# First attention group in halves, early weight splits four steps later, one wait less, last block stored in halves

**Profiler page.** The page is one execution under the profiler, slowest core; times in us unless marked ns, Lnnn a source line. Parts: engine busy times, 40 slices in busy tenths (PEclk is TensorE's granted clock), DMA queues, the critical chain, the costliest instruction groups (busy, mean ns, idle before and its releaser), DMA issues.

```text
span 504.0 us, 7183 instructions
## 1 busy us (share of the span) xinstructions
PE 493.1 (98%) x2678; PEld 436.6 (87%) x2678; DVE 211.2 (42%) x528; ACT 175.6 (35%) x365; POOL 155.1 (31%) x163
## 2 busy tenths in 40 slices
PE   6899999999999999999999999999999999999997
PEld 5789999999999989999888998888888888888885
DVE  5777776776766327754222232121131131211312
ACT  4788766776675432112441231100100110110010
POOL 3644542633331589503105057960000000000000
PEclk9799999999999999999999999999999999999999
DMA  7554323432211234200202023410020000200002
GB/s 235 175 200 139 98 94 86 157 107 85 84 45 48 78 96 126 69 1 16 63 0 84 1 64 103 128 62 1 0 84 1 0 1 0 82 3 0 1 0 83
DMA packets 19189, 34.03 MB, mean 68 GB/s; under 512 B 2256, under 2 KB 4560, under 8 KB 19152
## 3 DMA queue, kind: packets, MB, share of 16 engines
q1 hardware_dynamic: 19008, 33.55, 21.4%
q10 hardware_dynamic: 144, 0.00, 0.0%
HBM read 30.39 MB, written 3.15 MB: 67 GB/s over the span
## 4 chain that ended last, share of the span: by engine, by line
PE 91%; DMA 2%; DVE 2%; POOL 2%; ACT 1%; issue 1%; SPq 0%; DVEq 0%; ACTq 0%
PE bank L966 24%; PE bank L967 24%; PE bank L968 24%; PE bank L1039 7%; PE bank L1005 3%; PE bank L981 2%; PE bank L982 2%; PE bank L1047 2%; PE bank L1021 1%; PE bank L1205 1%; DMA stage<-w_in 1%; DMA stage<-w_sp 1%; DVE q_st L778 1%; POOL wsp_lo L542 1%; DMA par_i<-params 1%
## 5 line engine op out<-in xcount | busy, mean ns | idle before, releaser
L955 DVE SCALAR_TENSOR_TENSOR hch_lo<-bank,hch_hi 128x512 fp32r<-128x512 f32 x36 | 24.9, 691 | 153.8 <-ACT hch_hi L737 153.8
L737 ACT ACTIVATE hch_hi<-bank 128x512 fp32r<-128x512 f32 x36 | 21.5, 598 | 169.0 <-PE bank L968 169.0
L617 ACT ACTIVATE probs<-masked,small 128x288 f32<-128x288 f32 (+1 forms) x96 | 49.0, 511 | 33.6 <-DVE small L789 32.8
L968 PE MATMUL bank<-up_hi,wc_lo 128*128 128x512 f32 x144 | 56.0, 389 | 0.0
L967 PE MATMUL bank<-up_lo,wc_hi 128*128 128x512 f32 x144 | 56.0, 389 | 0.0
L967 PE MATMUL bank<-hch_lo,wc_hi 128*128 128x512 f32 x144 | 56.0, 389 | 0.0
L966 PE MATMUL bank<-up_hi,wc_hi 128*128 128x512 f32 x144 | 56.0, 389 | 0.0
L966 PE MATMUL bank<-hch_hi,wc_hi 128*128 128x512 f32 x144 | 56.0, 389 | 0.0
L968 PE MATMUL bank<-hch_hi,wc_lo 128*128 128x512 f32 x144 | 56.0, 389 | 0.0
L789 DVE CUSTOM_DVE_ANT_0 masked<-bank,masks 128x288 f32<-128x288 f32 (+1 forms) x96 | 40.7, 427 | 32.3 <-PE bank L982 29.5
L520 POOL TENSOR_TENSOR k_lo<-k_raw,k_hi 128x512 fp32r<-128x512 f32 x24 | 30.7, 1279 | 69.8 <-ACT k_hi L585 69.8
(11 more groups left out here) (123 smaller groups left out, 1029.0 us busy)
## 6 DMA issues: line engine op xcount, KB each, us to landing
k_raw<-kT SPq DMA_DIRECT2D x24, 256.0 KB, 2.9
q_raw<-qT SPq DMA_DIRECT2D x24, 256.0 KB, 3.0
stage<-w_c SPq DMA_DIRECT2D x24, 256.0 KB, 2.7
v_sl<-vL SPq DMA_DIRECT2D x12, 264.0 KB, 2.9
outT<-out_sb SPq DMA_DIRECT2D x12, 256.0 KB, 2.6
stage<-w_sp SPq DMA_DIRECT2D x12, 192.0 KB, 2.6
stage<-w_in SPq DMA_DIRECT2D x8, 256.0 KB, 3.3
stage<-w_out SPq DMA_DIRECT2D x4, 256.0 KB, 3.1
```

The lines of the kernel that those rows point to most:

```text
L617: act.activation(probs[:, n % N_PROB, 0:w], masked[:, n % N_MASKED, 0:w], ACT.Exp, bias=least[:, n % 8:n % 8 + 1], scale=-1.0).then_inc(ex ...
L737: act.activation(hch_hi[:, u[2] % N_HCH, :], bank[:, :], ACT.Relu).then_inc(hi_ready, 1)
L955: dve.scalar_tensor_tensor(out=hch_lo[:, f % N_HCH, :], in0=bank[:, :], scalar=0.0, in1=hch_hi[:, f % N_HCH, :], op0=ALU.max, op1=ALU.subt ...
L968: return pe.matmul(out, a_lo, b_hi, start=False, stop=last, skip_group_check=skip)
```

**Starting point.**

- median of 3 runs: 505.64 us (505.5 to 505.75)
- span of the profiled execution: 504.0 us
- TensorE matmul busy: 493.1 us, 98%
- TensorE weight load busy: 436.6 us, 87%
- VectorE busy: 211.2 us, 42%
- ScalarE busy: 175.6 us, 35%
- GpSimd busy: 155.1 us, 31%
- chain that ended last: 91% TensorE

**Reference program.**

```python
# q, k, v: (2, 8, 768, 64); n_sink 4, window 128
scores = scale * q @ k.T                       # kept: key < n_sink, or 0 <= row - key < window
a = exp(scores - max); a = a / (sum(a) + 1e-9)
x = (a @ v) as (2, 768, 512)
h = relu(x @ w_in)                             # w_in (512, 1024)
u, v = h[..., :512], h[..., 512:]
v_n = (v - mean) / sqrt(var + 1e-6)            # over the last axis
x = (u * (w_spatial @ v_n + b_spatial)) @ w_out
h = relu(x.T @ w_tok1) @ w_tok2                # tokens 768 -> 256 -> 768
u = x + h.T
out = u + relu(u @ w_ch1) @ w_ch2              # channels 512 -> 1536 -> 512
```

**Patch.** Five things are changed. The keys and queries of group 0 are loaded and split in two halves of two heads each, with semaphores of their own for the first halves; the first query half is issued from the ScalarE queue. The matmuls on ones are 6 instead of 14. The early weight pieces are split four steps later, at steps 6, 10 and so on, their loads are issued later in the order of loads, and the first dense units wait for each row of the weights instead of for all four. The first spatial unit no longer waits for the release of all banks of the first stage. The last 128x512 block of the output is added and stored in two halves.

```diff
-N_IDLE = 14
+N_IDLE = 6
...
             def load_qk(g):
                 if g >= 2:
-                    sp.wait_ge(k_ready, g - 1)
+                    sp.wait_ge(k_ready, g)
...
-                    if 5 <= g + 1 < EARLY:
-                        stage_in(g + 1)
+                    if 3 <= g - 2 < EARLY:
+                        stage_in(g - 2)
...
-            load_qk(0)
+            sp.dma_start(k_raw[:, 0, 0:256], kT[0, :, 0:256]).then_inc(s_first_k, 16)
+            sp.dma_start(k_raw[:, 0, 256:512], kT[0, :, 256:512]).then_inc(s_k[0], 16)
+            sp.dma_start(q_raw[:, 0, 256:512], qT[0, :, 256:512]).then_inc(s_q[0], 16)
             load_qk(1)
             load_v(0)
             load_sink_keys(0)
             load_qk(2)
-            for n in range(3):
-                stage_in(n)
+            stage_in(0)
             load_v(1)
             load_qk(3)
-            stage_in(3)
+            stage_in(1)
+            stage_in(2)
             load_sink_values(0)
-            stage_in(4)
...
+            c, d = LAST_BLOCK
+            for half in range(2):
+                cols = slice(256 * half, 256 * half + 256)
+                sp.wait_ge(out_ready, c * KT + d + 1 + half)
+                sp.dma_start(outT[P * d:P * d + P, CHUNK * c + 256 * half:CHUNK * c + 256 * half + 256],
+                             out_sb[:, d, cols]).then_inc(s_last[half], 16)
...
+            def k_first(half):                      # GpSimd
+                hs = slice(2 * half, 2 * half + 2)
+                raw = k_raw[:, 0, 256 * half:256 * half + 256].rearrange("p (h c) -> p h c", c=P)
+                pool.wait_ge(k_high_done, half + 1)
+                pool.tensor_tensor(k_lo[:, hs, 0:P], raw, k_hi[:, hs, 0:P], ALU.subtract).then_inc(k_ready, 1)
...
-                if n % 4 == 2 and n // 4 < EARLY:
-                    low_weight(n // 4)
+                if n % 4 == 2 and 0 <= n // 4 - 1 < EARLY:
+                    low_weight(n // 4 - 1)
...
             act.dma_start(par_i[:, :], params).then_inc(s_par, 16)
-            k_high(0)
-            q_high(0)
+            act.dma_start(q_raw[:, 0, 0:256], qT[0, :, 0:256]).then_inc(s_first_q, 16)
+            for half in range(2):
+                k_first(half)
+                q_first(half)
...
-                if n % 4 == 2 and n // 4 < EARLY:
-                    weight_high(n // 4)
+                if n % 4 == 2 and 0 <= n // 4 - 1 < EARLY:
+                    weight_high(n // 4 - 1)
...
+            def q_first(half):                      # VectorE; half 0 inside first_mask, half 1 behind it
+                cols = slice(256 * half, 256 * half + 256)
+                dve.wait_ge(q_high_done, half + 1)
+                dve.scalar_tensor_tensor(out=q_st[D:P, 0, cols], in0=q_raw[D:P, 0, cols], scalar=-float(D) ** -0.5,
+                                         in1=q_st[D:P, 0, cols], op0=ALU.mult, op1=ALU.subtract).then_inc(q_ready, 1)
...
+                    if (c, d) == LAST_BLOCK:
+                        for half in range(2):
+                            cols = slice(256 * half, 256 * half + 256)
+                            dve.tensor_tensor(out_sb[:, d, cols], acc_bank[d][:, cols], out_sb[:, d, cols],
+                                              ALU.add).then_inc(out_ready, 1)
+                        continue
...
-                if n % 4 == 0:
-                    pe.wait_ge(q_ready, g + 1)
-                    pe.wait_ge(k_ready, g + 1)
+                if n % 4 == 0 or n == 2:
+                    pe.wait_ge(q_ready, g + 2 if n else 1)
+                    pe.wait_ge(k_ready, g + 2 if n else 1)
...
-                        if t == 0:
-                            pe.wait_ge(w_lo_ready, need["win1"])
                         pe.wait_ge(x_lo_ready, t + 1)
                         for k in range(KT):
+                            if t == 0:
+                                pe.wait_ge(w_lo_ready, need["win1"] - KT + k + 1)
...
                     pe.wait_ge(x_lo_ready, TILES)
-                    pe.wait_ge(first_free, len(FIRST_UNITS))
```

More of the change, by code:

```diff
@@ L55 @@
 N_HCH = 3
+LAST_BLOCK = (N_CHUNK - 1, KT - 1)
 def turn_step(m):
@@ L296, in build @@
         s_q, s_k = [sem(f"q_loaded{i}") for i in range(2)], [sem(f"k_loaded{i}") for i in range(2)]
+        s_first_k, s_first_q = sem("first_keys_loaded"), sem("first_queries_loaded")
         s_ks, s_vs = sem("sink_keys_loaded"), sem("sink_values_loaded")
@@ L330, in build @@
         s_out = [sem(f"out_stored{d}") for d in range(KT)]
+        s_last = [sem(f"last_half_stored{i}") for i in range(2)]
         units = []
@@ L407, in load_qk @@
                 if g >= 2:
-                    sp.wait_ge(k_ready, g - 1)
+                    sp.wait_ge(k_ready, g)
                 sp.dma_start(k_raw[:, g % 2, :], kT[g // 2, :, 512 * (g % 2):512 * (g % 2) + 512]).then_inc(s_k[g % 2], 16)
                 if g >= 2:
-                    sp.wait_ge(q_ready, g - 1)
+                    sp.wait_ge(q_ready, g)
                 sp.dma_start(q_raw[:, g % 2, :], qT[g // 2, :, 512 * (g % 2):512 * (g % 2) + 512]).then_inc(s_q[g % 2], 16)
@@ L498, in _ @@
                 for d in range(KT):
+                    if (c, d) == LAST_BLOCK:
+                        continue
                     sp.wait_ge(out_ready, c * KT + d + 1)
                     sp.dma_start(outT[P * d:P * d + P, CHUNK * c:CHUNK * c + CHUNK], out_sb[:, d, :]).then_inc(s_out[d], 16)
+            c, d = LAST_BLOCK
[4 more added lines that the diff above has]
+                             out_sb[:, d, cols]).then_inc(s_last[half], 16)
             for d in range(KT):
-                sp.wait_ge(s_out[d], 16 * N_CHUNK)
+                sp.wait_ge(s_out[d], 16 * (N_CHUNK - (d == LAST_BLOCK[1])))
+            for half in range(2):
+                sp.wait_ge(s_last[half], 16)
         @block.gpsimd
@@ L518, in k_prepare @@
                 raw = k_raw[:, g % 2, :].rearrange("p (h c) -> p h c", c=P)
-                pool.wait_ge(k_high_done, g + 1)
+                pool.wait_ge(k_high_done, g + 2)
                 pool.tensor_tensor(k_lo[:, hs, c0:c0 + P], raw, k_hi[:, hs, c0:c0 + P], ALU.subtract).then_inc(k_ready, 1)
@@ L553, in split_vn @@
                 pool.tensor_tensor(vn_lo[b][:, i, :], v_sb[:, t % 2, :], vn_hi[b][:, i, :], ALU.subtract).then_inc(vn_ready, 1)
-            k_prepare(0)
+            k_first(0)
+            k_first(1)
             for n in range(N_STEP + 4):
@@ L586, in k_high, with k_first @@
                                ACT.Copy).then_inc(k_high_done, 1)
+            def k_first(half):
+                act.wait_ge(s_k[0] if half else s_first_k, 16)
+                act.activation(k_hi[:, 2 * half:2 * half + 2, 0:P],
+                               k_raw[:, 0, 256 * half:256 * half + 256].rearrange("p (h c) -> p h c", c=P),
+                               ACT.Copy).then_inc(k_high_done, 1)
+            def q_first(half):
+                cols = slice(256 * half, 256 * half + 256)
+                act.wait_ge(s_q[0] if half else s_first_q, 16)
+                act.activation(q_st[:, 0, cols], q_raw[:, 0, cols], ACT.Copy, scale=-float(D) ** -0.5).then_inc(q_high_done, 1)
             def q_high(g):
@@ L758, in first_mask @@
                                               op0=ALU.mult, op1=ALU.add))
+                q_first(0)
                 dve.tensor_scalar(sink_keep, key_sb, par[:, 0:1], None, ALU.is_lt)
@@ L774, in later_keeps, with q_first @@
                 dve.tensor_tensor(second_keep, prev_keep, sink_keep, ALU.max).then_inc(keeps_ready, 1)
+            def q_first(half):
+                cols = slice(256 * half, 256 * half + 256)
+                dve.wait_ge(q_high_done, half + 1)
+                dve.scalar_tensor_tensor(out=q_st[D:P, 0, cols], in0=q_raw[D:P, 0, cols], scalar=-float(D) ** -0.5,
+                                         in1=q_st[D:P, 0, cols], op0=ALU.mult, op1=ALU.subtract).then_inc(q_ready, 1)
             def q_low(g):
-                dve.wait_ge(q_high_done, g + 1)
+                dve.wait_ge(q_high_done, g + 2)
                 dve.scalar_tensor_tensor(out=q_st[D:P, g % 2, :], in0=q_raw[D:P, g % 2, :], scalar=-float(D) ** -0.5,
@@ L872, in _ @@
             first_mask()
-            q_low(0)
+            q_first(1)
             for n in range(N_STEP + 4):
@@ L1071, in first_quarters @@
                         _, part, d = u
-                        if part == 0 and d == 0:
-                            pe.wait_ge(w_lo_ready, need["win0"])
                         if d == 0:
@@ L1076, in first_quarters @@
                         for k in range(KT):
+                            if part == 0 and d == 0:
+                                pe.wait_ge(w_lo_ready, need["win0"] - KT + k + 1)
                             own = slice(P * d, P * d + P)
```

**Effect.** Faster: a run takes 0.62% less time than it did.

| | before | after |
|---|---|---|
| median time | 505.75 us of 5 runs (505.5 to 506.65) | 502.56 us of 5 runs (502.04 to 503.24) |
| ratio to before | 1 | 0.9938 (0.9927 to 0.9950) |
| span of the profiled execution | 504.0 us | 501.4 us |
| TensorE matmul busy | 493.1 us | 491.1 us |
| VectorE, ScalarE, GpSimd busy | 211.2, 175.6, 155.1 us | 210.7, 175.7, 155.8 us |

What follows compares the result with a forecast made beforehand. TensorE, 98% busy from about 30 to 500 us, was taken to set the end; gains of 1.9 + 0.3 + 0.6 + 0.7 + 0.1 = 3.6 us gave 502.0 us, between 500.2 and 503.9.

Steps and rivals of the forecast that it cites:

- the later splits: Start-up: ScalarE no longer stands 1.70 us at its first weight split, with TensorE starving 2.20 us; gain 1.9 us.
- the halves: Start-up: splitting group 0 lets VectorE mask the first scores a little earlier; gain 0.3 us.
- the waits by rows: Before the first dense matmul: removes the 0.32 us wait and part of the idle time around it; gain 0.6 us.
- The spatial stage: TensorE's 1.04 us gap there: the first unit no longer waits for the last first-stage bank release; gain 0.7 us.
- The low clock: Start-up rival: after six idle matmuls TensorE stays at 1.2 GHz through the first 30 us; 507 us, slower 0.03.
- The tail: End of the kernel: half of the last store starts some 0.35 us earlier, against one more issue; gain 0.1 us.

**Why the prediction was right, and which terms were off.**

The forecast was 502.0 us, between 500.2 and 503.9; the kernel took 502.56 us against 505.75, ratio 0.9938 (0.9927 to 0.9950). The direction, the size and the main cause were right, but two terms were off in opposite ways, and that the sum came so close is in part luck. For the start-up the forecast had 2.8 us (1.9 for the later splits, 0.3 for the halves, 0.6 for the waits by rows), and the trace shows 1.24; for all that follows it had 0.8 us, and the trace shows 1.36. Its argument that the start-up, one gap and the tail are all that can give time holds, and more strictly than it said: 98% is TensorE's share of the whole span, and from 30 to 500 us it was busy for 99.8%.

**The main cause: ScalarE no longer stands before a weight that has not landed.** Before, ScalarE stood still for 1.70 us at its first weight split and TensorE starved for 2.20 us behind it. With the splits four steps later, their loads behind the attention loads, and the waits by rows, and nothing else changed, the kernel took 503.48 us against 505.64, ratio 0.9955 (0.9941 to 0.9970): 2.3 us of the 3.1. The forecast had 1.9 + 0.6 = 2.5 us for it. In the profile of that kernel the keys of the third group were taken up by ScalarE at 11.16 us instead of 13.14. The share of the waits by rows can be read between the scores of step 16 and the first dense matmul: 1.36 us before (26.62 to 27.98), 0.87 us in the changed kernel (25.87 to 26.74), so 0.5 us against 0.6 forecast.

**The spatial stage: right in cause, too small in size.** The forecast said that the idle time of 1.04 us there was not a wait for the last normalised tile, which the profile named, but for the release of the last first-stage bank, since the first unit needs only six of the twelve tiles. In the changed kernel the first spatial matmul starts at 180.93 us, while that tile is still being written (180.65 to 181.94), and the idle time is gone, all 1.04 us of it and not 0.7. With only the later splits in, the wait kept, the 1.04 us stayed. Why TensorE used to start only some 0.5 us after the end of ScalarE's last pass (182.90 to 183.41) is not settled.

**Splitting group 0: the step that failed.** The forecast gave it a gain of 0.3 us, because VectorE would mask the first scores earlier. It gave no row for this, and it did not ask what the first masked scores wait for in VectorE's own queue. There the first query half was put in the middle of the chain that builds the first mask, and the mask is what the first masked scores wait for. The chain stood still for 1.22 us until ScalarE had rounded that half. Its remaining operations then fell beside GpSimd's split of the next keys: one of 0.29 us took 1.24 us and a split of 0.42 us took 0.98 us. The order in the queue alone does not decide it: with 14 matmuls on ones and the same order, the keys landed later in the profiled execution, the operation of 0.29 us kept its 0.29 us, and the first masked scores came at 7.70 us. The trace of the change itself shows the bad case; which case its other four executions had is not known. In that trace the first masked scores came at 9.56 us instead of 7.65, and the start-up of that execution gave 1.24 us instead of the forecast 2.8. With that one operation moved behind the chain the kernel took 501.29 us, ratio 0.9914 (0.9901 to 0.9927), 1.2 us less than as it was written, and the first masked scores came at 6.91 us. With group 0 whole and 14 matmuls on ones it took 501.6 us, ratio 0.9917 (0.9903 to 0.9931). Against the kernel that has both the halves and 14 matmuls (502.85 us, 0.9944) that is 1.4 us, against the change as timed 1.1 us, with intervals that just overlap in both cases; so the halves cost some 1.1 us net, at the edge of what the intervals can show. With the chain freed, the halves may be worth the 0.3 us of the forecast: the first dense matmul came at 24.71 us with them and 6 matmuls on ones, and at 25.04 us without them and with 14. The times of the two do not separate them.

**The low clock: a rival, and not the cause.** The forecast's strongest way to a slower kernel was that six matmuls on ones instead of 14 leave TensorE at 1.2 GHz. It did stay there: the granted clock was 0.50 from before 9 us to about 22 us, against about 13.4 to 20.2 us before. It cost nothing that can be measured. With 14 matmuls on ones the changed kernel took 502.85 us, ratio 0.9944 (0.9928 to 0.9959), no better than with six. That alone does not settle it, since the clock fell there as well, from 12.1 to 19.0 us. But the way from the first masked scores to the first dense matmul took 17.18 us in the changed kernel (9.56 to 26.74), with more than 12 us of it at 0.50, and 17.80 us with 14 matmuls on ones (7.70 to 25.50), with 7 us at 0.50; with group 0 whole it took 17.38 us. The start-up ended late in the changed kernel because the masks came late, and not because the steps behind them ran longer. In the kernel of 501.29 us, the one with the first query half moved behind the mask chain, TensorE was slow from 6.1 us to 16.7 us by the length of its matmuls, and the kernel was still the fastest. From the scores of step 8 to those of step 16 the changed kernel took 10.30 us (15.57 to 25.87), at a mean granted clock of 0.69, and the kernel before 10.26 us (16.36 to 26.62) at 0.81. The steps keep their pace at either level: TensorE's busy time in the stretch is 9.43 us before and 9.96 us after, so the slow clock uses up its idle time and no more, while ScalarE is busy for 8.63 and 8.76 us and hands the work back and forth with VectorE. The rows for the two stretches, before and after:

```profile
16.36:26.62 10.26, 9.43 (x58) 8.65 (x59) 7.64 (x28) 8.63 (x20) 4.93 (x4) 0.81 0.50 158
15.57:25.87 10.30, 9.96 (x59) 9.77 (x58) 7.65 (x28) 8.76 (x20) 4.94 (x4) 0.69 0.71 244
```

**The tail: nothing.** The forecast gave the halved last block 0.1 us. The time from the end of the last matmul to the end went from 3.34 to 3.30 us. The two half sums take 0.76 us where one sum took 0.69, and the issue of the last store ends 1.40 us after the last matmul (498.10 to 499.50) instead of 1.08 (500.66 to 501.74). The kernel then ends 1.90 us after that issue instead of 2.26: the smaller store is over sooner, and the second issue takes that gain away.

By the times, the parts are 2.3 us for the later splits, 1.9 us for the missing wait at the spatial stage with the halved last block (from 503.48 us, with the later splits alone, to 501.6 us with these two added), and 1.1 us lost by the halves of group 0 with 6 matmuls on ones, together 3.1 us. The sum closes because each part is the difference to the next kernel, and each ratio has an interval of 0.6 to 0.7 us to each side. The middle part is the loosest: in the traces it is only 1.08 us. The kernel with the later splits alone had its shortest execution profiled, 0.95 us below its median, and where its other executions lost that time is open.

**What to carry to other kernels.**

An operation that is moved forward in an engine's queue can hold up everything behind it: before splitting a tile to start it sooner, look at what stands behind it in that queue, and whether the first consumer needs that other work first. A load that is waited for in an in-order queue costs most when the work behind it is the work that feeds the bottleneck; here, moving it four steps back gave 2.3 us, where the bottleneck had starved for 2.20 us. And where a profile names a releaser that the program does not wait for, go through the waits in the program and ask which of the others ended last.

**What was not expected of the hardware.**

An operation of VectorE with two operands in SBUF stood still beside GpSimd. The same sum of two 128x128 tiles took 0.29 us where GpSimd's 128x512 split started after it (6.65 against 7.37 us), and 1.24 us where that split had begun 0.28 us before it (6.65 against 6.93 us); it ended 0.14 us after GpSimd's operation. Which case came depended on when transfers landed. The Trainium skill, "SBUF — State Buffer", section "SBUF: two separate sides", says that a VectorE operation with two SBUF inputs and a GpSimd operation that reads SBUF share a port pair as an exclusive lock, whoever starts first keeping it for the whole instruction. By that rule the order of starts decides, and the trace agrees: 0.29 us when VectorE was first, 1.24 us when GpSimd was. It holds the other way round too: in the kernel with group 0 whole, GpSimd's rounding of the sink keys began at 8.22 us, just behind a VectorE split at 8.21, and took 0.96 us, against 0.45 us in the changed kernel.

The granted clock in the profile does not show every slow stretch of TensorE. In the kernel with the first query half moved behind the mask chain (501.29 us) it reads 1.00 from 8 to 10 us, while score matmuls of 128 columns take 0.41 us; at a shown clock of 0.50 they take 0.41 us, and 0.28 us at full pace. The first matmuls on ones are as slow in every kernel, 0.63 us or more for each of the six against 0.39 us for the fastest where there are 14, with the clock also shown as 1.00. The duration of a known matmul is the surer sign.
